# Second product of the last stage as seven block products per 256 tokens, with the activation's slope applied in the first product's pass

**Profiler page.** How to read it: one execution, slowest core, us unless ns; L and a number is a source line. 1 busy time by engine, 2 the same in 40 slices (tenths; PEclk the granted TensorE clock), 3 DMA queues, 4 the chain that set the end, 5 groups by cost and what they waited for, 6 DMA issues and landing times.

```text
span 1360.9 us, 22369 instructions
## 1 busy us (share of the span) xinstructions
PE 1335.2 (98%) x7820; PEld 1152.4 (85%) x7821; DVE 842.7 (62%) x1110; ACT 427.0 (31%) x613; POOL 165.1 (12%) x228
## 2 busy tenths in 40 slices
PE   8999899999989999998999999999999999999998
PEld 7888688888878888887999999999978888888887
DVE  7899842225564343538767777678966666666652
ACT  6887621113432332324201212023322222222211
POOL 3564121112121211211000000000000000000000
PEclk9999999999989999998999999999999999999999
DMA  8884461116465425326343433444444444444463
GB/s 276 277 291 147 167 218 39 46 39 201 149 228 188 144 82 219 118 90 203 118 148 132 140 122 123 140 138 138 144 116 117 116 116 116 116 116 119 119 117 53
DMA packets 180258, 193.41 MB, mean 142 GB/s; under 512 B 24832, under 2 KB 130304, under 8 KB 179712
## 3 DMA queue, kind: packets, MB, share of 16 engines
q1 hardware_dynamic: 172960, 172.41, 40.2%
q0 software_dynamic: 6112, 19.93, 4.3%
q10 hardware_dynamic: 1152, 0.66, 0.2%
HBM read 125.07 MB, written 67.37 MB: 141 GB/s over the span
## 4 chain that ended last, share of the span: by engine, by line
PE 90%; DVE 7%; issue 1%; ACT 1%; DMA 1%; DVEq 0%; POOL 0%; ACTq 0%; SPq 0%; POOLq 0%
PE ps_p L403 13%; PE ps_p L405 13%; PE ps_p L404 13%; PE ps_h L405 5%; PE ps_h L403 5%; PE ps_h L404 5%; PE ps_y L403 5%; PE ps_y L405 5%; PE ps_y L404 5%; PE ps_o L405 5%; PE ps_o L404 5%; PE ps_o L403 5%; PE ps_hT L1669 2%; DVE a L1168 1%; PE ps_xT L1663 1%
## 5 line engine op out<-in xcount | busy, mean ns | idle before, releaser
L403 PE MATMUL ps_p<-b_hi,w_hi 128*128 128x272 f32 x896 | 259.4, 289 | 4.2 <-DVE b_lo L1391 4.2
L404 PE MATMUL ps_p<-b_lo,w_hi 128*128 128x272 f32 x896 | 259.5, 290 | 0.0
L405 PE MATMUL ps_p<-b_hi,w_lo 128*128 128x272 f32 x896 | 259.5, 290 | 0.0
L403 PEld LDWEIGHTS ps_p<-b_hi,w_hi 128*128 128x128 f32 x896 | 169.5, 189 | 5.3 <-DVE b_lo L1391 5.3
L405 PEld LDWEIGHTS ps_p<-b_hi,w_lo 128*128 128x128 f32 x896 | 169.8, 190 | 0.0
L404 PEld LDWEIGHTS ps_p<-b_lo,w_hi 128*128 128x128 f32 x896 | 169.2, 189 | 0.0
L1329 DVE COPY hid<-ps_h 128x512 f32<-128x512 f32 x72 | 49.8, 692 | 168.5 <-PE ps_h L405 162.7
L403 PE MATMUL ps_y<-w_hi,hidT_hi 128*128 128x512 f32 x296 | 123.7, 418 | 1.2 <-DVE w_lo L1030 1.2
L403 PE MATMUL ps_h<-w_hi,xgT_hi 128*128 128x512 f32 x296 | 120.8, 408 | 0.3 <-DVE xgT_lo L1087 0.3
L1458 DVE SCALAR_TENSOR_TENSOR neg<-gt,alpha 128x2048 f32<-128x2048 f32 x33 | 75.6, 2292 | 71.5 <-DMA gt<-acts 71.5
L1469 DVE TENSOR_TENSOR g_lo<-gt,g_hi 128x2048 fp32r<-128x2048 f32 x34 | 77.9, 2292 | 65.5 <-ACT g_hi L982 65.5
(11 more groups left out here) (263 smaller groups left out, 2345.1 us busy)
## 6 DMA issues: line engine op xcount, KB each, us to landing
acts<-gb SPq DMA_DIRECT2D x128, 272.0 KB, 2.1
stage<-in_moe_w SPq DMA_DIRECT2D x32, 1024.0 KB, 5.5
gt<-acts SPq DMA_DIRECT2D x32, 1024.0 KB, 6.1
xN_all<-in_xN SPq DMA_DIRECT2D x8, 1024.0 KB, 6.2
rows_x<-xrow SPq DMA_DIRECT2D x32, 256.0 KB, 2.8
out_rows<-orow SPq DMA_DIRECT2D x32, 256.0 KB, 2.1
yz<-rows_y SPq DMA_DIRECT2D x30, 256.0 KB
xs_all<-in_xT SPq DMA_DIRECT2D x7, 1024.0 KB, 6.8
```

The lines of the kernel that those rows point to most:

```text
L403: pe.matmul(out, s_hi, m_hi, start=start, stop=False)
L404: pe.matmul(out, s_hi, m_lo, start=False, stop=False)
L405: return pe.matmul(out, s_lo, m_hi, start=False, stop=stop)
```

**Old kernel.**

| | us |
|---|---|
| median of three runs | 1362.93 |
| lowest, highest | 1361.74, 1363.39 |
| span of the profiled execution | 1360.9 |
| PE busy in it | 1335.2 (98%) |
| PEld busy | 1152.4 (85%) |
| DVE busy | 842.7 (62%) |
| ACT busy | 427.0 (31%) |
| POOL busy | 165.1 (12%) |

**Reference program.**

```python
# attention read between x (8,8,512,64) and state (8,8,32,64), both ways -> 4352 rows of 512
x = attn_outputs_as_rows
# mixture of experts: 8 experts, 512 -> 1024 -> 512, top 1, scaled by the gate
x = moe(x)
# last stage
h = x @ w_in                                         # 4352x512 @ 512x2048
g = np.maximum(h, 0.0) + alpha * np.minimum(h, 0.0)  # alpha: one slope for each of 2048 columns
out = g @ w_out                                      # 4352x2048 @ 2048x512
```

**Patch.** The second product also works on 2x2 blocks, for each 256 tokens (17 groups) and 2 x 1024 rows and 2 x 256 columns of w_out, with seven block products. GpSimd makes the sums of blocks of w_out (`sums_out`) during the first product's last group, and four sums of blocks of the activations (`sums_in`) for each half step. A step covers half of the 8 blocks; two steps make a group. VectorE adds the seven PSUM results into `orow`. The slope is applied before `acts` is stored: ScalarE writes relu(-h) and relu(h) (`rectify`), VectorE adds -alpha times the first to the second (`slope`). `gb` has four buffers in place of two. `negative`, `rectify` and `tile_low` on whole tiles of 128x2048 go.

```diff
+            def sums_out(c):     # POOL, 128x256 each
+                pool.tensor_tensor(sums[:, 3, :], b12, b11, ALU.subtract).then_inc(sum_o_made, 1)
+                pool.tensor_tensor(sums[:, 0, :], b22, b12, ALU.subtract).then_inc(sum_o_made, 1)
...
+            def sums_in(s, j, loaded):     # POOL, 128x4x128 each
+                if not (isinstance(s, int) and s == 0):
+                    wait_apart(pool, a_lo_ready, 7 * s)
+                wait_apart(pool, g_loaded[j], loaded)
+                pool.tensor_tensor(gs[0][:], a21, a22, ALU.add).then_inc(gs_made, 1)
+                pool.tensor_tensor(gs[2][:], a11, a21, ALU.subtract).then_inc(gs_made, 1)
+                wait_apart(pool, gs_made, 4 * s + 1)
+                pool.tensor_tensor(gs[1][:], gs[0][:], a11, ALU.subtract).then_inc(gs_made, 1)
+                wait_apart(pool, gs_made, 4 * s + 3)
+                pool.tensor_tensor(gs[3][:], a12, gs[1][:], ALU.subtract).then_inc(gs_made, 1)
...
+            def rectify(g, c, h):     # ACT
+                act.wait_ge((c12_ready, c22_ready)[h], n + 1)
+                act.activation(neg[:, h, :], gb[c % 4][:, h, :], ACT.Relu, scale=-1.0).then_inc(neg_made[h], 1)
+                act.activation(gb[c % 4][:, h, :], gb[c % 4][:, h, :], ACT.Relu).then_inc(pos_made[h], 1)
+            def out_high(c):
+                act.wait_ge(product_ready[P3], (B - 1) * NP + c + 1)
+                act.wait_ge(sum_o_made, 4 * c + 4)
+                for to, piece in zip(out_pieces(w_hi, c), raw_pieces(c)):
+                    act.activation(to, piece, ACT.Copy).then_inc(wo_hi_ready, 1)
+            def acts_high(s, j, product, loaded):
+                act.wait_ge(a_used, 7 * s - 6 + product)
+                act.activation(a_hi[product][:], a_of(j, product), ACT.Copy).then_inc(a_hi_ready, 1)
...
+            def slope(g, c, h):     # DVE
+                dve.wait_ge(neg_made[h], n)
+                dve.wait_ge(pos_made[h], n)
+                dve.scalar_tensor_tensor(out=gb[c % 4][:, h, :], in0=neg[:, h, :], scalar=less_alpha[:, f:f + 1],
+                                         in1=gb[c % 4][:, h, :], op0=ALU.mult, op1=ALU.add).then_inc(acts_made[h], 1)
             def group(g, last=False):
...
+                    if split:
+                        out_low(c - 1, (1,))
+                    if again and not ending:
+                        slope(*before, 1)
                     dve.wait_ge(u3_ready, n + 1)
...
-            def negative(t, k, use, neg=neg_):
-            def rectify(t, k, neg=neg_):
-            def tile_low(t, k):
+            def step(b, j, last=False):     # DVE
+                for product in range(7):
+                    if j % 2 == 1:
...
+                        elif product == P6:
+                            add_out(u2, P6, done, part[0][:, 0:2 * P], v2_ready)
...
+                    if not last:
+                        acts_low(s + 1, (j + 1) % 4, product)
...
-            def down(t, k, fresh=False):
-                for i in range(KFF):
-                    mm = three(pe, ps_o[k % 2], g_hi[k % 2][:, f, :], g_lo[k % 2][:, f, :], w_out(w_hi, f), w_out(w_lo, f),
-                               i == 0, i == KFF - 1)
+            def out_product(s, j, p):     # PE, 256 columns
+                pe.wait_ge(a_lo_ready, 7 * s + p + 1)
+                for i in range(4):
+                    c = 4 * q + i
+                    if isinstance(s, int) and s < 2:
+                        pe.wait_ge(wo_lo_ready, 4 * c + WO_PIECE[p])
+                    mm = three(pe, ps_out(p), a_hi[p][:, i, :], a_lo[p][:, i, :], w_out(w_hi, p, c), w_out(w_lo, p, c),
+                               c == 0, c == NP - 1)
+                mm.then_inc(a_used, 1)
```

More of the change, by code:

```diff
@@ L428, in w_in, with w_out, w_pair, raw_pieces @@
             return w[slot // CH][:, c0:c0 + P]
[L430 to L440, removed]
+        def w_out(w, product, i):
+            slot = SLOT[product]
+            c0 = slot % CH * CW
+            return w[slot // CH][:, c0:c0 + CW].rearrange("p (k f l) -> p k f l", k=2, l=P)[:, :, i, :]
+        def w_pair(w, pair, i):
+            c0 = 2 * pair % CH * CW
+            return w[2 * pair // CH][:, c0:c0 + 2 * CW].rearrange("p (o k f l) -> p o k f l", o=2, k=2, l=P)[:, :, :, i, :]
+        def raw_pieces(i):
+            raw, sums = raw_o[i % 2], sum_o[i % 2]
+            halves = "p o (k l) -> p o k l"
+            return (raw[:, :, 0:DM // 2].rearrange(halves, k=2), sums[:, 0:2, :].rearrange(halves, k=2),
+                    sums[:, 2:4, :].rearrange(halves, k=2), raw[:, 1, DM // 2:DM].rearrange("p (k l) -> p k l", k=2))
+        def out_pieces(w, i):
+            return w_pair(w, 0, i), w_pair(w, 1, i), w_pair(w, 2, i), w_out(w, P3, i)
+        WO_PIECE = {P1: 1, P2: 1, P7: 2, P4: 2, P6: 3, P5: 3, P3: 4}
+        SUM_AT = {P5: 1, P7: 2, P6: 3, P3: 4}
+        GS = {P5: 0, P6: 1, P7: 2, P3: 3}
+        def a_of(j, product):
+            if product in GS:
+                return gs[GS[product]][:]
+            h, t = {P1: (0, 0), P2: (1, 0), P4: (1, 1)}[product]
+            return gq[j][h][:, :, t * P:(t + 1) * P]
+        def ps_out(product):
+            return ps_pp[:, product, 0:2 * P]
+        def free_acts(eng, h, n, i):
+            eng.wait_ge(acts_stored[h][i], 16 * (n + 1))
         block = ctx.enter_context(nc.Block())
@@ L573, in load_states @@
[L573 to L583, removed]
+                                 gb[c % 4][:, h, :]).then_inc(acts_stored[h][c % 4], 16)
@@ L585, in _, with store_group @@
+            def store_group(b, par):
+                wait_apart(sp, o_scaled, 4 * b + 2 * par + 2)
+                sp.dma_start(out_v[bass.ds(b * TB + par * 2 * P, 2 * P), :].rearrange("(h p) d -> p h d", p=P),
+                             orow[par][:]).then_inc(o_stored[par], 16)
             load_y(0, (0, 1))
             sp.wait_ge(y_loaded, 16 * 5)
[L587 to L590, removed]
+            sp.wait_ge(w_lo_ready, E * CH + 1)
@@ L591, in _ @@
+            for c in range(2):
+                load_out(c)
             with sp.Fori(0, B - 1) as g:
@@ L628, in _, with out_step @@
-            for k in range(2):
-                sp.wait_ge(o_stored[k], 16 * (1 + XT // 2 + 4))
+                    sp.wait_ge(acts_stored[h][i], 16 * (1 + B * NP // 4))
+            def out_step(b, j):
+                wait_apart(sp, a_lo_ready, 28 * b + 7 * j + 7)
+                if isinstance(b, int) and b == B - 1:
+                    if j < 2:
+                        load_states(j)
+                else:
+                    for h in range(2):
+                        load_acts(b + 1, j, h)
+                if j == 2:
+                    store_group(b, 0)
+                elif j == 0 and not (isinstance(b, int) and b == 0):
+                    store_group(b - 1, 1)
@@ new lines, in _, with store_states @@
+            for j in range(4):
+                out_step(0, j)
+            with sp.Fori(1, B - 1) as b:
+                for j in range(4):
+                    out_step(b, j)
+            for j in range(4):
+                out_step(B - 1, j)
+            store_group(B - 1, 1)
+            def store_states(h, js):
+                sp.wait_ge(o_scaled, 4 * B + 2 - h)
+                for j in js:
+                    r = (4 * h + j) * TB + S
+                    sp.dma_start(out_v[r:r + NS, :], orow[0][j * NS:(j + 1) * NS, h, :]).then_inc(o_stored[0], 16)
@@ L632, in _ @@
+            store_states(1, range(4))
+            store_states(0, range(2))
+            sp.wait_ge(o_stored[0], 16 * (B + 8))
+            sp.wait_ge(o_stored[1], 16 * B)
         @block.gpsimd
@@ new lines, in _ @@
+            pool.wait_ge(w_lo_ready, E * CH + 2)
+            for c in range(2):
+                sums_out(c)
+            for c in range(NP):
+                if c + 2 < NP:
+                    sums_out(c + 2)
+                if c == 2:
+                    sums_in(0, 0, 32)
+                if c == 6:
+                    sums_in(1, 1, 32)
+            for j in (2, 3):
+                sums_in(j, j, 32)
+            with pool.Fori(1, B) as b:
+                for j in range(4):
+                    sums_in(4 * b + j, j, 32 * b + 32)
@@ L744, in _ @@
+            for j in range(2):
+                sums_in(4 * B + j, j, 32 * B + 256)
         @block.scalar
@@ L962, in copy_p1 @@
                 act.activation(part[0][:], ps_p[P1], ACT.Copy).then_inc(p1_copied, 1)
-            def group(g, last=False):
+            def rectify(g, c, h):
+                n = NP * g + c
+                act.wait_ge((c12_ready, c22_ready)[h], n + 1)
+                if not (isinstance(n, int) and n == 0):
+                    act.wait_ge(acts_made[h], n)
+                act.activation(neg[:, h, :], gb[c % 4][:, h, :], ACT.Relu, scale=-1.0).then_inc(neg_made[h], 1)
+                act.activation(gb[c % 4][:, h, :], gb[c % 4][:, h, :], ACT.Relu).then_inc(pos_made[h], 1)
@@ new lines, in out_high @@
+            def out_high(c):
```

(179 more changed lines are left out.)

221 lines of the change are left out of this document (121 added, 100 removed).

**Estimate beforehand.** TensorE was taken to bound both products of the last stage. Summing -42 (second product) + 10 (group waits) + 5 (last group) + 4 (hand-over) + 1 (tail) = -22 us gave 1341 us, range 1324 to 1366.

**Effect.** Run time went up by 0.54%.

The changed kernel takes 1370.05 us (median of four runs, 1369.37 to 1370.24), the kernel before 1363.16 us in the same comparison (1361.74 to 1363.47). The ratio is 1.0054, 95% interval 1.004 to 1.0069: slower by 7 us, where 1341 us was forecast.

The account below looks back on a forecast made before the run.

Parts of the forecast that it names:

- The second product needs 2,856 matmuls of 256 columns at 0.118 to 0.120 us: Second product: 256-column matmuls keep following the columns, 339 us where 381 us were needed, removing 42 us.
- The rival that the loading of 128x128 weights sets the pitch at 0.1257 us: Second product: pitch stays 0.1257 us however few the columns; gain 22 us, kernel 1363 us; no separate chance given.
- 20 us given back: Debts over the whole kernel: 10 us of group waits, 5 last group, 4 hand-over, 1 tail.
- GpSimd's four sums a step, 5 to 8 us, stay hidden: Second product: four sums of activations at 1.2 to 1.9 us each fit, closely, within a 10 us step.
- The rival at 2.5 us each: Second product: slowed GpSimd sums make a step 11.3 us, the product 384 us, kernel 1385 us; no separate chance given.
- VectorE's slope passes make TensorE wait 1 to 2 us a group: First product: 11.5 us of slope passes on top of 31.2 busy in 42 us; 10 us lost in all.
- the bunching: First product: VectorE's 42.7 us of work a group lies around the last blocks, where low halves are made too.
- Splitting w_out's combinations costs 5 us in the last group: Last group of the first product: ScalarE and VectorE split W_out's seven combinations while GpSimd makes sums, 5 us more.
- the hand-over 4 us: Change from first to second product: 4 us lost.
- activations queue behind the last group's work: Hand-over: the second product's first activations wait behind the last group's splits and sums, the reason for the 4 us.

**Why the prediction was wrong.**

The main cause of the measured outcome, 7 us slower, is the work that the change gave VectorE in the first product: with the slope's pass on VectorE left out the kernel takes 1337.7 us, 32 us less than the changed kernel. The sums of w_out that GpSimd makes beside it come second: without them it takes 1354.9 us, 15 us less. The saving in the second product came, and was a little larger than forecast (43.8 us). It was eaten by 3.08 us at each of seven joints between token groups (21.5 us), 14.5 us in the last group, 11.5 us more than before at the hand-over to the second product, 3 us at the start and 1 us at the end. All but the last of these losses were forecast at half of their size or less, or not at all. A block below is one chunk of one group of the first product, 42 matmuls and 5.28 us of TensorE; a joint is the place between the last blocks of a group and the first of the next.

- *The second product needs 2,856 matmuls of 256 columns at 0.118 to 0.120 us, 42 us less in all.* Right, and a little small: at 0.1180 us each they take 337.0 us, where 1,632 at 0.2333 us took 380.8. The rival that the loading of 128x128 weights sets the pitch at 0.1257 us fell with it. (Its time was also added up 2 us too high: 22 us gained and 20 us given back make 1361 us and not 1363.)
- *GpSimd's four sums a step, 5 to 8 us, stay hidden in a step of 84 matmuls, 10 us.* Right. They took 1.31 to 1.74 us each and from 1051 to 1331 us of the span TensorE was busy throughout. The rival at 2.5 us each didn't come.
- *VectorE's slope passes make TensorE wait 1 to 2 us a group, 10 us in all.* The place and the engine were right, the size was half of what it is: 21.5 us. With the passes left out and all else kept, the joints lose nothing. With ScalarE's passes left out instead, the joints keep all of it and the kernel takes 1368.9 us. The step that failed is how the wait was sized. I named the bunching, but sized the wait from totals: VectorE's 42.7 us against the group's 42 us. The measured total is 41.8 us in a group that needs 42.24, so by that account nothing would be lost. What counts is the stretch from block 5 to block 1 of the next group: there lie the transposes, the sums and the seven low halves for the next group. The blocks of one group after the change, from block 1 to block 1:

```profile
691.36:696.63 5.27, 5.27 (x44) 5.27 (x43) 5.20 (x11) 2.81 (x5) 0.00 (x0) 1.00 0.53 170
696.63:701.91 5.28, 5.28 (x44) 5.28 (x43) 4.24 (x10) 2.58 (x5) 0.00 (x0) 1.00 0.61 205
701.91:707.19 5.28, 5.28 (x44) 5.28 (x43) 4.23 (x10) 2.58 (x5) 0.00 (x0) 1.00 0.47 157
707.19:712.47 5.28, 5.28 (x44) 5.28 (x43) 4.22 (x10) 2.58 (x5) 0.00 (x0) 1.00 0.47 159
712.47:717.75 5.28, 5.28 (x44) 5.28 (x43) 5.21 (x11) 2.58 (x5) 0.00 (x0) 1.00 0.20 74
717.75:723.03 5.28, 5.28 (x44) 5.28 (x43) 5.14 (x10) 2.58 (x5) 0.00 (x0) 1.00 0.24 90
723.03:729.54 6.51, 6.02 (x47) 5.69 (x46) 6.48 (x14) 6.43 (x12) 0.00 (x0) 1.00 0.23 86
729.54:736.67 7.13, 5.95 (x42) 5.11 (x41) 7.10 (x15) 2.79 (x6) 0.00 (x0) 1.00 0.21 78
```

  (Columns: window and length in us, then PE, PEld, DVE, ACT, POOL busy us with instructions, clock, DMA share, GB/s.) In three light blocks VectorE has 4.2 us of work for 5.28 and waits. In the other five it has 5.20 + 5.21 + 5.14 + 6.48 + 7.10 = 29.1 us of work, where TensorE needs 26.4 us: 2.7 of the 3.08 us lost. At the joint it is busy 6.48 of 6.51 and 7.10 of 7.13 us, and TensorE waits for it, by the profile for the low halves of the next group's operand (engine, tile and line waited for: us in total, times, longest, over six groups):

```profile
PE ps_p L404 <- DVE b_lo L1558: 9.6, 24, 0.6
```

  In the light blocks TensorE is already at its full pace (busy 5.28 of 5.28 us), so it gets no lead there that it could spend in the heavy ones. Two kernels with six of the 16 slope passes less show it. Taken out of the light blocks they give the joints nothing (45.3 us a group, 1366.3 us in all; the 3.7 us gained come mostly from the last group). Taken out of the heavy ones they free the joints entirely (42.2 us a group, 1344.6 us), with VectorE's total the same to 0.2 us.
- *Splitting w_out's combinations costs 5 us in the last group, the hand-over 4 us.* This step missed by most: 14.5 and 11.5 us. I costed GpSimd's sums by themselves and VectorE's passes by their time alone. But while GpSimd works, VectorE's passes with both operands in SBUF get longer. Without the sums the kernel takes 1354.9 us, 15 us less than the changed kernel: the last group loses 5.6 us instead of 14.5, and at the hand-over 8.8 us are lost where the changed kernel loses 12.9 and the kernel before 1.4. With the sums made but not waited for it takes 1367.5 us, so about 13 of those 15 us are not waits for their results (the last group gets 4 us back, and the start took 1.1 us longer in that run). In the last four blocks of the last group VectorE is busy for 26.6 of 26.7 us without the sums, for 31.5 of 31.6 us with them beside, and for 31.5 of 35.6 us in the changed kernel: 4.9 us are longer passes, and 4.1 us are VectorE idle, nearly all of it waiting for ScalarE, whose high halves wait for the sums. The Trainium skill, page "SBUF — State Buffer", section "SBUF: two separate sides", says that a VectorE instruction with two SBUF inputs and a GpSimd instruction that reads SBUF exclude each other for their whole length. The trace agrees: in the last group 256-element splits of w_out took 416 ns without GpSimd's sums and 778 ns with them, while additions with one operand from PSUM took 432 and 428 ns.
- *Nothing was put down for the start of the first product.* It cost 3 us. The sums of w_out's first two chunks fall right where VectorE prepares the first group, which TensorE waits for. A 128x544 pass took 1.26 us there and 0.72 us before; without the sums the start loses nothing.
- *At the hand-over, activations queue behind the last group's work.* The queue was forecast, its length and what lengthens it were not. TensorE waits 9.76 us at once for the low half of the second step's first activation (the first matmul after it, and windows around it: columns as above):

```profile
1033.52 0.58 PE L404 MATMUL ps_p<-w_hi,a_hi 128*128 128x256 f32 x1 [9.76 <-DVE a_lo L1576]
```
```profile
1025.00:1030.00 5.00, 0.00 (x0) 0.00 (x0) 5.00 (x4) 2.85 (x6) 4.24 (x3) 0.59 0.30 111
1030.00:1035.00 5.00, 1.48 (x7) 1.48 (x8) 5.00 (x9) 2.15 (x5) 0.00 (x0) 0.50 0.48 124
1035.00:1040.00 5.00, 5.00 (x27) 5.00 (x27) 4.06 (x7) 1.65 (x3) 2.79 (x2) 0.55 1.08 360
1040.00:1045.00 5.00, 5.00 (x45) 5.00 (x44) 3.57 (x6) 1.79 (x3) 3.19 (x3) 1.00 0.32 65
```

  VectorE is busy 5.00 of 5.00 us in both of the first windows; it has the last four slope passes and the splits of w_out's chunks 6 and 7 ahead of the activations. GpSimd's sums of activations lengthen this queue: two slope passes took 3.49 us beside them and two more took 1.47 us after them.

```profile
1024.77 3.49 DVE L1584 SCALAR_TENSOR_TENSOR gb<-neg,less_alpha,gb 128x544 f32<-128x544 f32 x2
1031.39 1.47 DVE L1584 SCALAR_TENSOR_TENSOR gb<-neg,less_alpha,gb 128x544 f32<-128x544 f32 x2
```

  The granted clock is 0.50, that is 1.2 GHz, in the window where TensorE starts again, and 0.55 over the next one, which holds 27 matmuls where the window after it, at 1.00, has 45: about 2 us more in that window alone.

What stays open: without the slope on VectorE and without the sums in one kernel the losses may overlap, which wasn't run. The last group has more than one limit: without any slope pass on VectorE it still loses 8.6 us, and without those of chunks 4 to 6 it loses 13.8, with VectorE busy for only 28.4 of 34.9 us in its last four blocks. The granted clock over these four blocks was 0.81 in the changed kernel and 1.00 without the sums; what that difference costs there isn't separated. Whether the same slope passes in the light blocks would keep the joints free wasn't tried; that the place alone decides is shown only by leaving passes out.

**What to carry to other kernels.**

Ask of an engine that is to take on work not only whether its busy time still fits the period, but whether it fits every stretch in which the engine that it feeds has no lead to spend, here a few blocks of 5.28 us. Work that fits in total (41.8 of 42.2 us) cost 3.08 us a group where it met work that was already bunched. And when work is given to GpSimd as if it were free, price the VectorE passes that run beside it: those that read two operands from SBUF took up to nearly twice their time on average here (778 against 416 ns).

**What the runs showed of the hardware.**

- The pitch of float32r matmuls with a fresh 128x128 weight each followed the columns: 0.2333 us at 512, 0.1257 us at 272, 0.1180 us at 256. At these widths the weight load set no floor that shows.
- VectorE beside GpSimd: at the start of the first product, 128x544 passes with two SBUF operands took 1.25 and 1.26 us while GpSimd made its sums (its lines are at the end), and 0.71 us after the last of them. In the last group, additions with one operand from PSUM kept their time beside GpSimd (428 ns, and 432 ns without its sums).

```profile
637.06 1.25 DVE L1552 TENSOR_TENSOR yz<-yT 128x544 f32<-128x544 f32 x1
638.23 1.26 DVE L1554 TENSOR_TENSOR yz<-yT,yz 128x544 f32<-128x544 f32 x1
...
642.38 0.71 DVE L1558 TENSOR_TENSOR b_lo<-yT,b_hi 128x544 fp32r<-128x544 f32 x1
```
```profile
637.68 1.22 POOL L807 TENSOR_TENSOR sum_o<-raw_o 128x256 f32<-128x256 f32 x1
...
640.15 1.09 POOL L811 TENSOR_TENSOR sum_o<-raw_o,sum_o 128x256 f32<-128x256 f32 x1
```

- The scalar_tensor_tensor form with a per-partition scalar took 0.77 us for 544 elements where a tensor_tensor took 0.72 us, both alone.
